# A causal mask divided between VectorE and GpSimd

**Profile.** One profiled execution on the slowest core, in us unless ns is written; L12 is line 12 of the kernel. 1 busy time (PEld: TensorE's weight loads), 2 busy tenths in 40 slices (PEclk: granted clock), 3 DMA queues, 4 the chain that ended last, 5 costly groups with the idle time before them and its releaser, 6 DMA issues. The chain is left out here.

```text
span 894.1 us, 12055 instructions
## 1 busy us (share of the span) xinstructions
PE 672.2 (75%) x4130; PEld 606.3 (68%) x4131; DVE 713.1 (80%) x1036; ACT 552.6 (62%) x860; POOL 321.9 (36%) x316
## 2 busy tenths in 40 slices
PE   0027358675957496597799999999999999999930
PEld 0017347564847495587699888888888888888930
DVE  3999997899799959646678888888788888879761
ACT  5151455365526333665788878978887987987810
POOL 0000005200530000001466657657656666765731
PEclk9999975877687787898999999999999999999985
DMA  8230310332004100472001000100100100010011
GB/s 262 107 142 1 158 53 11 133 86 90 10 27 106 71 19 18 112 295 61 12 0 36 36 1 1 36 36 1 36 35 0 36 35 0 1 36 1 1 71 39
DMA packets 50223, 49.57 MB, mean 55 GB/s; under 512 B 29745, under 2 KB 44593, under 8 KB 47601
## 3 DMA queue, kind: packets, MB, share of 16 engines
q1 hardware_dynamic: 38288, 43.28, 14.5%
q10 hardware_dynamic: 9984, 4.72, 1.9%
q0 software_dynamic: 1888, 0.81, 0.3%
HBM read 37.77 MB, written 15.79 MB: 60 GB/s over the span
## 5 line engine op out<-in xcount | busy, mean ns | idle before, releaser
L1437 POOL TENSOR_TENSOR quad<-quad,hsq 128x512 f32<-128x512 f32 x96 | 126.9, 1321 | 87.6 <-ACT hsq L1484 87.4
L1429 POOL TENSOR_TENSOR g_lo<-g,g_hi 128x512 fp32r<-128x512 f32 x96 | 124.7, 1299 | 69.7 <-ACT g_hi L1509 69.5
L1723 PE MATMUL pA<-w_out_hi,g_hi 128*128 128x394 f32 x384 | 132.7, 346 | 7.4 <-DVE rows L1597 5.1
L1724 PE MATMUL pA<-w_out_lo,g_hi 128*128 128x394 f32 x384 | 131.2, 342 | 0.0
L1725 PE MATMUL pA<-w_out_hi,g_lo 128*128 128x394 f32 x384 | 131.2, 342 | 0.0
L1577 DVE SCALAR_TENSOR_TENSOR num<-g,coef,pR 128x512 f32<-128x512 f32 x96 | 71.7, 747 | 72.9 <-ACT pR L1503 67.9
L1707 PE MATMUL pH<-xT_hi,w_in_hi 128*128 128x512 f32 x288 | 116.0, 403 | 8.8 <-DVE g L1587 5.5
L1709 PE MATMUL pH<-xT_hi,w_in_lo 128*128 128x512 f32 x288 | 114.5, 397 | 0.0
L1708 PE MATMUL pH<-xT_lo,w_in_hi 128*128 128x512 f32 x288 | 114.4, 397 | 0.0
L938 PE MATMUL pS<-q_area,kT 96*128 96x128 f32 x384 | 65.5, 330 | 35.8 <-DVE probs L841 31.9
L1483 ACT ACTIVATE quad<-pH,coef 128x512 f32<-128x512 f32 x96 | 65.4, 681 | 33.0 <-PE pH L1709 32.9
(11 more groups left out here) (212 smaller groups left out, 1519.9 us busy)
## 6 DMA issues: line engine op xcount, KB each, us to landing
qin<-in_q_dram SPq DMA_DIRECT2D x4, 1152.0 KB, 8.8
vt<-in_v_dram SPq DMA_DIRECT2D x24, 192.0 KB, 4.0
kin<-in_k_dram SPq DMA_DIRECT2D x4, 1152.0 KB, 5.1
x_cols<-xout ACTq DMA_DIRECT2D x48, 96.0 KB, 2.1
xT<-x_cols SPq DMA_DIRECT2D x6, 768.0 KB, 4.3
out_dram<-rows SPq DMA_DIRECT2D x6, 768.0 KB, 3.6
are<-in_a_re_dram SPq DMA_DIRECT2D x3, 1152.0 KB, 5.1
aim<-in_a_im_dram SPq DMA_DIRECT2D x3, 1152.0 KB, 7.6
```

The costliest lines, as they stand in the source:

```text
L1429: nc.gpsimd.tensor_tensor(g_lo[:, f % RG, :], g[:, f % RG, :], g_hi[:, f % RG, :].bitcast(f32), ALU.subtract).then_inc(g_split, 1)
L1437: nc.gpsimd.tensor_tensor(quad[:, t, :], quad[:, t, :], hsq[:, t, :], ALU.add).then_inc(quad_ready, 1)
L1723: T.matmul(pA[t][:, 0:W], g_hi[:, f % RG, ts], w_out_hi[:, f, :], start=(f == 0), stop=False)
L1724: T.matmul(pA[t][:, 0:W], g_hi[:, f % RG, ts], w_out_lo[:, f, :], start=False, stop=False)
```

**Timings so far.**

| what | value |
|---|---|
| median of three runs | 893.24 us |
| the profiled execution's own time | 895.83 us |
| its span | 894.1 us |
| mean granted TensorE clock | 0.909 |
| busy: PE, VectorE, ScalarE, GpSimd | 75%, 80%, 62%, 36% |
| masks of the scores, L841 | 48 of 684 ns |
| VectorE waits for scores in these masks | 33.8 us in 18 waits |
| PE waits for these masks, L938 | 31.9 us in 5 waits |
| GpSimd's joins, L509 and L511 | 28 of 420 ns and 28 of 377 ns |

**Reference program.**

```python
def _attn_ref(q, k, v, a_re, a_im):          # 4 batches, 8 heads, 768 tokens, 48 columns
    mag = np.sqrt(a_re * a_re + a_im * a_im)
    scale = np.minimum(mag, 0.999) / (mag + 1e-06)
    a_re_n, a_im_n = (a_re * scale, a_im * scale)
    for t in range(S):                       # a complex state decays by the gates of token t
        new_re = ar * S_re - ai * S_im
        new_im = ar * S_im + ai * S_re
        S_re, S_im = (new_re + k_t v_t, new_im)
        y[:, :, t] = q_t @ S_re
# then x = y by token; a rational layer (384 -> 2048 -> 384), and a layer of 8 experts
```

**Modification.** In each chunk ScalarE copies the second half of the scores (heads 4 to 7) unmasked to `probs`, and GpSimd masks it there in place by an affine select. VectorE masks only heads 0 to 3. GpSimd's join and carry of the next batch move from the start of the step to between its masks: the join before the mask of chunk 2, the carry before that of chunk 4. The join of batch 1, which was issued before the first step, is issued inside it.

```diff
--- before.py
+++ after.py
@@ -409,6 +409,8 @@
         act_copied = sem("act_copied")
         scores_ready = sem("scores_ready")
         probs_ready = sem("probs_ready")
+        raw_ready = sem("raw_ready")
+        masked_ready = sem("masked_ready")
         ktok_ready = sem("ktok_ready")
         ktok_copied = sem("ktok_copied")
         y_ready = sem("y_ready")
@@ -618,15 +620,22 @@
                 if JOIN_SEGMENTS[b] == "gpsimd":
                     join_segments(pool, T, chain, b, par)
 
+            def mask(b, c):
+                half = probs[:, c % 2, HH:H, :]
+                pool.wait_ge(raw_ready, b * NC + c + 1)
+                T.affine_select(out=half, in_=half, compare_op=ALU.is_ge, fill=0.0, base=0,
+                                pattern=[[0, HH], [1, P]], channel_multiplier=-1).then_inc(masked_ready, 1)
+
             def step(i, par, follow, scan_follows):
                 chain.restart()
-                if follow and CARRY_IN[i + 1] == "gpsimd":
-                    carry_in(pool, T, chain, i + 1, 1 - par)
-                if scan_follows:
-                    join(i + 2, par)
+                for c in range(NC):
+                    if follow and c == 2:
+                        join(i + 1, 1 - par)
+                    if follow and c == CARRY_AT + 1 and CARRY_IN[i + 1] == "gpsimd":
+                        carry_in(pool, T, chain, i + 1, 1 - par)
+                    mask(i, c)
 
             join(0, 0)
-            join(1, 1)
             batches(step)
 
         @block.scalar
@@ -689,8 +698,15 @@
                     nc.scalar.copy(dst[:, :, j:j + JG],
                                    banks[g % 4][0:C2, :].rearrange("k (j p) -> k p j", j=JG)).then_inc(act_copied, 1)
 
+            def copy_scores(b, c):
+                act.wait_ge(scores_ready, (b * NC + c) * 2 + 2)
+                nc.scalar.copy(probs[:, c % 2, HH:H, :],
+                               pS[1][:, :].rearrange("s (h t) -> s h t", h=HH)).then_inc(raw_ready, 1)
+
             def copy_ktok(b, c):
                 for hh in range(2):
+                    if hh == 1 and c > 0:
+                        copy_scores(b, c)
                     act.wait_ge(ktok_ready, (b * (NC - 1) + c) * 2 + hh + 1)
                     nc.scalar.copy(ktok[:, c % 2, hh * HH:(hh + 1) * HH, :],
                                    pK[hh][:, 0:HH * C2].rearrange("t (h k) -> t h k", h=HH)).then_inc(ktok_copied, 1)
@@ -712,6 +728,7 @@
 
             def step(i, par, follow, scan_follows):
                 chain.restart()
+                copy_scores(i, 0)
                 if scan_follows:
                     squares(i + 2, par)
                 if follow:
@@ -722,6 +739,8 @@
                 for c in range(NC):
                     if c < NC - 2:
                         copy_ktok(i, c + 1)
+                    elif c < NC - 1:
+                        copy_scores(i, c + 1)
                     if follow and c == NC - 1:
                         norm_inverse(i + 1)
                     copy_outputs(i, c)
@@ -836,11 +855,9 @@
                                 unit[:, par, :, 1:3, :], ALU.mult).then_inc(q_ready, 1)
 
             def mask(b, c):
-                for hh in range(2):
-                    dve.wait_ge(scores_ready, (b * NC + c) * 2 + hh + 1)
-                    V.tensor_tensor(probs[:, c % 2, hh * HH:(hh + 1) * HH, :],
-                                    pS[hh][:, :].rearrange("s (h t) -> s h t", h=HH),
-                                    causal[:, :].unsqueeze(1).broadcast_to([P, HH, P]), ALU.mult).then_inc(probs_ready, 1)
+                dve.wait_ge(scores_ready, (b * NC + c) * 2 + 1)
+                V.tensor_tensor(probs[:, c % 2, 0:HH, :], pS[0][:, :].rearrange("s (h t) -> s h t", h=HH),
+                                causal[:, :].unsqueeze(1).broadcast_to([P, HH, P]), ALU.mult).then_inc(probs_ready, 1)
 
             def step(i, par, follow, scan_follows):
                 chain.restart()
@@ -931,7 +948,7 @@
             def scores(b, c, hh):
                 n = (b * NC + c) * 2 + hh
                 if c >= 1:
-                    pe.wait_ge(probs_ready, (b * NC + c - 1) * 2 + hh + 1)
+                    pe.wait_ge((probs_ready, raw_ready)[hh], b * NC + c)
                 for i in range(HH):
                     h = hh * HH + i
                     cols = slice(h * S + c * P, h * S + (c + 1) * P)
@@ -972,7 +989,7 @@
                     pe.wait_ge(y_copied, b * NC + c)
                 for h in range(H):
                     if h % HH == 0:
-                        pe.wait_ge(probs_ready, (b * NC + c) * 2 + h // HH + 1)
+                        pe.wait_ge((probs_ready, masked_ready)[h // HH], b * NC + c + 1)
                     cols = slice(h * S + c * P, h * S + (c + 1) * P)
 
                     y = pY[h % 2 * ODD:h % 2 * ODD + D, h // 2 * P:(h // 2 + 1) * P]
```

**Effect.** The edit cost 3.2% of the run time.

The changed kernel took 922.44 us (median of 4 runs, 922.15 to 924.95) against 893.28 us before: a ratio of 1.0318, 95% interval 1.0279 to 1.0358. It is slower by 29 us; the forecast was 902 us, slower by 9, with a range up to 908.

What follows compares the result with a forecast made beforehand. VectorE was taken to bound the steps of batches 0 and 1. About 6 us lost in each (+12), -3 in batch 2's step and 0 in the last gave +9 on 893.28 us: 902 us, range 894 to 908.

Steps and rivals of the forecast that it cites:

- batch 2's step: Third batch's step, where VectorE carries in itself: it keeps some 3 us of saved masks and waits.
- VectorE bounds the first two steps: Steps of batches 0 and 1: VectorE almost gapless, PE idling for masks; about 6 us lost in each, +12.
- its wait for the carry makes the loss: Behind the gates, batches 0 and 1: carry applied 10.7 us after them, 2.7 before; loss 7.5 us, masks returning 1.3.
- the time saved in front: Start of a step: dropped mask and waits outweigh ScalarE's copy before the squares; gates end about 0.5 us earlier.
- the term of the join: GpSimd's join, now after mask 1: takes about 13 us and ends near the end of the gates.
- ScalarE's negation: After the gates, ahead of mask 3's score copy: 2.1 us, waiting for the gates.
- The chain behind the join: After the gates in line: negation 2.1, key copy 0.5, score copy 0.6, select 1.1, carry 6.4, together 10.7 us.
- the last step costs nothing: Last batch's step: not bound by VectorE, so the change costs 0 there.
- The rival told beforehand, 883 us: Early negation and copy, carry delay under 2 us: VectorE's 24 masks of 0.64 us save about 10 us; faster, 0.14.

**Why the prediction was right on the direction and wrong on the size.**

**The main cause.** The change put two chains that others wait for, the next batch's join and carry and now half of the masks, into one queue on GpSimd, which runs in the order of the program, at a time when VectorE runs the gates. With the old masks kept on VectorE and only the join and carry made to wait for masks 1 and 3, the kernel took 917.86 us, 1.0288 times the time before; with both issued earlier but half of the masks still on GpSimd it took 907.23 us; with GpSimd's select left out as well, 894.34 us, 0.9975 times the time before. So the order of join and carry makes most of the loss by itself: 25.5 of 29.2 us in the medians, and 15.1 of 19.3 us in the first two steps of the traces. A mask that is queued behind the join makes what is left when they are moved forward. The parts do not simply add: the delays overlap.

**Where the forecast lost its 17 us.** It counted +12 us for the first two steps, -3 for batch 2's step and 0 for the last, +9 in all. The traces have +19.3, +4.7 and +1.7.

**Right: VectorE bounds the first two steps, and its wait for the carry makes the loss.** VectorE's wait for the carry grew from 4.0 us in two waits to 30.0 us. These steps became 10.1 and 9.2 us longer, where about 6 each were forecast.

**Right in its sign, too small: the time saved in front.** The prediction let the gates end 0.5 us earlier. Counted from the step's first mask, in batch 1's step they ended at 25.4 us before and at 21.9 us after, so 3.5 us earlier; in batch 0's step 2.2 us. Ahead of that mask VectorE now waits 0.9 and 0.7 us for the squares, so that 2.6 and 1.5 us were gained. None of it was kept, since the carry was not there.

**Wrong: the term of the join.** The prediction said that the join takes about 13 us and ends near the end of the gates, so that ScalarE's negation sets when the carry starts. In batch 1's step it ran from 246.2 to 265.4, 19.2 us, and ended 7.0 us after the gates. Before, it ran 14.9 us, from 224.8 to 239.7, and ended 11.8 us ahead of the end of the gates:

```profile
224.76 1.56 POOL L507 COPY carries<-unit 48x16 f32<-48x16 f32 x1 [59.09 <-ACT unit L678]
...
239.46 0.22 POOL L511 TENSOR_TENSOR carries<-unit 48x16 f32<-48x16 f32 x1
```

Its start, counted from the step's first mask, came 11.1 us later and its run was 4.3 us longer. The latter is from VectorE: a join operation of 0.2 to 0.3 us took 2.4 to 2.6 us beside one of VectorE's gate operations, so the join made one step while VectorE made one. The start alone fits the forecast: 13 us from 246.2 on would have ended at 259.2, 0.8 us after the gates. What failed is the length, taken without the gaps between its operations and without what they meet on VectorE. The prediction also let ScalarE's negation wait for the gates alone. In ScalarE's program the copy of the carry values stands in front of it, and this copy needs the join's result; so the negation began only when the join had ended, 7.7 us after the gates. From the end of the gates to the application of the carry it took 15.7 us instead of the forecast 10.7. The chain behind the join was sized too long, not too short: it took 8.7 us of these 15.7, with 2.1 for the negation as forecast, 0.6 for the select (1.1 forecast) and 3.9 for the carry (6.4 forecast). Issuing the carry one mask earlier alone gave back only 3.2 and 3.4 us in the two steps, while VectorE still waited 11.3 us for the join's result.

**Wrong: batch 2's step.** A gain of some 3 us was forecast, from masks and waits saved; it took 4.7 us more. From its fourth chunk on it was 1.4 us shorter than before, but from the first mask to the fourth chunk's PE worked 23.1 us at a granted clock of 0.56, against 17.0 us at 0.80 before (windows of the timeline: length, busy us and count by engine PE, PEld, DVE, ACT, POOL, granted clock, DMA):

```profile
331.70:354.80 23.10, 22.26 (x148) 20.73 (x146) 7.76 (x34) 6.93 (x16) 1.30 (x2) 0.56 0.04 11
```

Eight matmuls of the scores took 1.97 us in this stretch, where the granted clock was 0.50 (from 332.8 to 345 us), the lower level of 1.2 GHz, and 1.08 us at 1.00, the higher one of 2.4 GHz, to which it rose near 353 us, after PE had been busy without a gap from 332.8 on. So this part lies in TensorE's clock. Whether the change brings it about is not settled. The long stretch is there with the carry alone put earlier (23.2 us at 0.56) and with join and carry early and the select left out (23.3 us at 0.56), which lost nothing in its median; it is not there, at 18.1 to 18.2 us and 0.72 to 0.73, with the join alone put earlier, with both put earlier, and with the old masks and the new order. So in these traces it follows neither the order nor the masks, and each trace is of one execution: thirteen executions of the kernel before, in one round, spread from 889.83 to 901.17 us.

**Wrong: the last step costs nothing.** It cost 1.7 us. GpSimd's select took 2.08 us in front of PE's last outputs, beside VectorE's last weight pieces, but it is not the main cause: with the select left out the step still cost 1.4 us. PE began these outputs after an idle time of 1.30 us, behind ScalarE's copy of the state, which now follows the copy of the scores; it had been 0.56 us before. It made them at a granted clock of 0.58 in 3.3 us, where it had taken 2.0 us at 1.00 before; with the select left out it was 0.65.

**The rival told beforehand, 883 us,** needed the masks taken off VectorE to shorten its steps. They do not at the head of a step: from the first mask to the next use of the root of the gates it is 6.7 us before and after, as VectorE now waits 3.2 us there for ScalarE instead of 0.7. With the select left out and GpSimd out of the way the first two steps did become 1.2 and 3.9 us shorter in the trace, but batch 2's step 4.9 us longer at the low clock; the median was that of the kernel before.

**What to carry to other kernels.**

Before work is moved to an engine that looks idle, list what else stands in its queue and who waits for that: here the idle engine held the one chain that the busy engine needed next. Find what VectorE runs at the hour at which GpSimd is to work, and price a chain of small GpSimd operations by the VectorE operations that it will meet, not by its mean before. And ask of the time freed whether the engine's next wait does not swallow it.

**What the runs showed of the hardware.**

GpSimd's small operations and VectorE's large ones on SBUF take turns. Beside three of VectorE's operations on the gates (2.56 to 2.62 us each, with two operands in SBUF) GpSimd's operations of 0.22 to 0.26 us took 2.42 to 2.55 us; beside a mask, whose scores come from PSUM, they took their 0.22 to 0.26 us. Two operands are not the only case: beside a scaling of the gates by VectorE, 1.35 us with one operand, such an operation took 1.32 us. It goes the other way too: with join and carry put early, the last gate operation took 3.75 us when two selects of 1.22 us together stood in its way. The Trainium skill, page "SBUF — State Buffer", section "Who interferes with whom", says that a VectorE instruction with two SBUF inputs contends with a GpSimd instruction that reads SBUF, and that the one that issues second is blocked until the first is done. The traces here agree that one waits for the other, with the numbers above. They do not settle the part on the order of issue: the gate operation of 3.75 us shows a start 0.1 us ahead of the two selects, and it was the one held up.

The select of 128x512 in place took 0.63 us undisturbed, not the 1.1 us scaled from the 128x128 one, and up to 3.02 us beside VectorE. The carry's products took 1.20 us each when VectorE stood still, against 2.4 and 2.5 us in the mean before.

The same stretch of PE's work, 147 or 148 matmul records at the head of batch 2's step, took 17.0 us at a mean granted clock of 0.80 in the kernel before, 18.1 to 18.2 us at 0.72 to 0.73 in four of the kernels (join early; join and carry early; these two and the squares first; order alone) and 23.1 to 23.3 us at 0.56 in three (the change; carry early; select left out).
